# The second layer's gate computed in SBUF instead of in the PSUM tile of h

### What is the reference?

```python
def _moe2_ref(x, w_in, w_out, a, b):          # x 1536 x 512, w_in 512 x 2048, w_out 2048 x 512
    h = x @ w_in
    h2 = h * h
    h3 = h2 * h
    P = a[0] + a[1] * h + a[2] * h2 + a[3] * h3
    Q = 1.0 + np.abs(b[0]) * np.abs(h) + np.abs(b[1]) * h2
    g = P / (Q + 1e-06)
    return (g @ w_out).astype(np.float32)
```

### What was edited?

The reciprocal is written over denom and the ratio over numer, both in SBUF; the splits read numer. The waits follow the buffers. TensorE may overwrite an h tile once ScalarE has read it (h_read) instead of when its g_lo is made. ScalarE's next write of a denom buffer waits for the ratio instead of the inverse, its next write of a numer buffer for g_lo instead of the ratio, each of two tiles before. The reciprocal waits for denom_ready alone.

```diff
                     if layer == 1 and not (isinstance(c2, int) and c2 < 4):
-                        pe.wait_ge(g2_ready, c2 - 3)
+                        pe.wait_ge(h_read, c2 - 3)
...
                 if not (isinstance(u, int) and u < 2):
-                    act.wait_ge(inverse_ready, u - 1)
+                    act.wait_ge(ratio_ready, u - 1)
                 act.wait_ge(square_ready, u + 1)
                 act.activation(denom[:, r, :], h_sq[:, :], ACT.Identity, scale=ab_sb[:, 7:8],
                                bias=ab_sb[:, 8:9]).then_inc(denom_square, 1)
                 if not (isinstance(u, int) and u < 2):
-                    act.wait_ge(ratio_ready, u - 1)
+                    act.wait_ge(g2_ready, u - 1)
                 act.activation(numer[:, r, :], ph, ACT.Identity, scale=ab_sb[:, 3:4],
                                bias=ab_sb[:, 2:3]).then_inc(line_ready, 1)
...
-                act.activation(g_hi[:, m % 2, :], ps_h_at(1, m), ACT.Copy).then_inc(g2_hi_ready, 1)
+                act.activation(g_hi[:, m % 2, :], numer[:, m % 2, :], ACT.Copy).then_inc(g2_hi_ready, 1)
...
                 dve.wait_ge(denom_ready, MC * blk + (m + 1))
-                dve.wait_ge(h_read, MC * blk + (m + 1))
-                dve.reciprocal(ps_h_at(1, m), denom[:, r, :]).then_inc(inverse_ready, 1)
+                dve.reciprocal(denom[:, r, :], denom[:, r, :]).then_inc(inverse_ready, 1)
...
-                dve.tensor_tensor(ps_h_at(1, m), numer[:, r, :], ps_h_at(1, m), ALU.mult).then_inc(ratio_ready, 1)
+                dve.tensor_tensor(numer[:, r, :], numer[:, r, :], denom[:, r, :], ALU.mult).then_inc(ratio_ready, 1)
...
-                dve.tensor_tensor(g_lo[:, r, :], ps_h_at(1, m), g_hi[:, r, :].bitcast(F32),
+                dve.tensor_tensor(g_lo[:, r, :], numer[:, r, :], g_hi[:, r, :].bitcast(F32),
                                   ALU.subtract).then_inc(g2_ready, 1)
```

### What did one profiled run look like?

How to read it: one execution, slowest core, us unless ns; L and a number is a source line. 1 busy time by engine, 2 the same in 40 slices (tenths; PEclk the granted TensorE clock), 3 DMA queues, 4 the chain that set the end, 5 groups by cost and what they waited for, 6 DMA issues and landing times.

```text
span 680.1 us, 9581 instructions
## 1 busy us (share of the span) xinstructions
PE 641.2 (94%) x3072; PEld 512.6 (75%) x3072; DVE 488.9 (72%) x778; ACT 320.5 (47%) x660; POOL 270.5 (40%) x225
## 2 busy tenths in 40 slices
PE   4775999999999999999999998999999999999995
PEld 3554777777777777778888886788877888878883
DVE  8998666666567666654544559888869888598883
ACT  4774333333223333332111156666667666676661
POOL 4659300000000000000444469577748766586771
PEclk8886999999999999999999999899999999999998
DMA  6674111110101011001122320000010000100001
GB/s 209 190 202 140 38 29 27 38 46 27 28 5 50 27 27 43 21 0 62 63 93 101 107 72 0 1 1 0 1 62 0 0 0 0 62 1 0 1 1 65
DMA packets 38933, 31.29 MB, mean 46 GB/s; under 512 B 9008, under 2 KB 33264, under 8 KB 38896
## 3 DMA queue, kind: packets, MB, share of 16 engines
q1 hardware_dynamic: 38896, 30.83, 15.0%
HBM read 27.67 MB, written 3.15 MB: 45 GB/s over the span
## 4 chain that ended last, share of the span: by engine, by line
PE 80%; DVE 11%; POOL 3%; issue 3%; ACT 2%; DMA 0%; SPq 0%; DVEq 0%; ACTq 0%; POOLq 0%
PE ps_h L543 27%; PE ps_y L566 19%; PE ps_y L568 17%; PE ps_s L543 4%; PE ps_s L489 4%; PE ps_o L543 4%; PE ps_o L515 3%; PE ps_o L504 2%; DVE rowmax L891 2%; DVE prob L911 2%; DVE xy_raw L911 2%; DVE prob L885 1%; POOL numer L1167 1%; POOL numer L1170 1%; POOL denom L1165 1%
## 5 line engine op out<-in xcount | busy, mean ns | idle before, releaser
L1158 POOL TENSOR_TENSOR win_lo<-stage,win_hi 128x1024 fp32r<-128x1024 f32 x8 | 19.2, 2401 | 274.2 <-DVE win_hi L934 274.2
L543 PE MATMUL ps_h<-xy_hi,win_hi 128*128 (+1 forms) x288 | 119.0, 413 | 0.7 <-DVE xy_lo L923 0.7
L543 PE MATMUL ps_h<-xy_lo,win_hi 128*128 (+1 forms) x288 | 112.9, 392 | 0.0
L543 PE MATMUL ps_h<-xy_hi,win_lo 128*128 (+1 forms) x288 | 112.7, 391 | 0.0
L958 DVE RECIPROCAL ps_h<-denom 128x512 f32<-128x512 f32 x24 | 80.6, 3360 | 18.8 <-POOL denom L1165 18.5
L685 ACT ACTIVATE g_hi<-g 128x512 fp32r<-128x512 f32 x48 | 30.3, 631 | 134.9 <-PE ps_y L566 128.9
L1165 POOL TENSOR_TENSOR denom<-denom,q_abs 128x512 f32<-128x512 f32 x48 | 62.9, 1311 | 74.7 <-ACT denom L705 74.7
L568 PE MATMUL ps_y<-wout_hi,g_hi 128*128 128x512 f32 x192 | 76.8, 400 | 7.9 <-DVE g_lo L970 7.9
L566 PE MATMUL ps_y<-g_hi,wout_hi 128*128 128x512 f32 x192 | 80.8, 421 | 0.0
L951 DVE TENSOR_TENSOR g_lo<-g,g_hi 128x512 fp32r<-128x512 f32 x48 | 33.2, 692 | 66.0 <-ACT g_hi L685 66.0
L568 PE MATMUL ps_y<-wout_hi,g_lo 128*128 128x512 f32 x192 | 76.0, 396 | 0.0
(11 more groups left out here) (140 smaller groups left out, 1292.1 us busy)
## 6 DMA issues: line engine op xcount, KB each, us to landing
stage<-in_w_in SPq DMA_DIRECT2D x8, 512.0 KB, 3.4
stage<-in_w_out SPq DMA_DIRECT2D x8, 512.0 KB, 3.3
qT<-in_q SPq DMA_DIRECT2D x48, 64.0 KB, 2.5
kT<-in_k SPq DMA_DIRECT2D x24, 128.0 KB, 2.4
vv<-in_v SPq DMA_DIRECT2D x24, 128.0 KB, 2.2
out<-xy_raw SPq DMA_DIRECT2D x12, 256.0 KB, 2.2
xy_raw<-in_w_in SPq DMA_DIRECT2D x4, 512.0 KB, 4.6
xy_raw<-in_w_out SPq DMA_DIRECT2D x4, 512.0 KB, 4.5
```

The costliest lines, as they stand in the source:

```text
L543: mm = pe.matmul(ps_h_at(layer, m), w[:, kc, cut], x[:, blk, kc, :], start=(kc == 0 and n == 0), stop=(kc == KC - 1 and n == 2))
```

### What were the times without the change?

| quantity | before |
|---|---|
| time, median of 3 (lowest to highest) | 681.86 us (680.96 to 681.91) |
| profiled execution | 681.86 us, span 680.1 us |
| busy share of the span: PE, DVE, ACT, POOL | 94%, 72%, 47%, 40% |
| PE busy in 470 to 500 us, second layer | 30.00 of 30 us, granted clock 1.00 |
| PE busy in 410 to 420 and 420 to 430 us, change of layer | 8.71 and 7.88 of 10 us, granted clock 1.00 and 0.83 |
| reciprocal, 128x512 | 3360 ns |
| g_lo of the first layer, 128x512, all operands in SBUF | 692 ns |
| g_lo and ratio of the second layer, 128x512 | 674 and 684 ns |
| GpSimd's three operations of a tile | 1311, 1288, 1297 ns |

### What was predicted before the run?

TensorE was taken to bound the second layer at 5.44 us a tile, gate steps mattering only at its five g_lo waits. 681.9 + 1.3 + 1.0 + 0.3 = 684.5, less some for overlaps: 684.0 us, range 681.3 to 686.8.

### Faster or slower?

The edit cost 0.67% of the run time.

| quantity | before | after |
|---|---|---|
| time, median of 6 (lowest to highest) | 681.88 us (680.96 to 683.50) | 686.37 us (685.32 to 688.78) |
| ratio of the times, 95% interval | | 1.0067 (1.0050 to 1.0085) |
| profiled execution, span | 681.86, 680.1 us | 685.47, 683.7 us |
| busy share: PE, DVE, ACT, POOL | 94%, 72%, 47%, 40% | 94%, 77%, 48%, 45% |
| DVE busy in 444 to 499 us | | 55.00 of 55 us |

The changed kernel is 4.5 us slower. Groups of instructions of the changed kernel from 400 us on: busy us, mean ns of one, and idle time before with its releaser.

The account below looks back on a forecast made before the run.

Parts of the forecast that it names:

- A gate step matters only where TensorE already waits for g_lo, which is at five places: Second layer: five waits, 7.9 us in all, at the change of layer, two block borders and tail; VectorE has 0.90 us slack.
- The prediction's warning that GpSimd's work per tile could pass 5.44 us: Worse case: a reciprocal with an SBUF result also slows GpSimd, whose 3.9 us per tile could pass 5.44.
- Two SBUF operands collide with GpSimd: Ratio and split, all operands in SBUF while GpSimd works: contention of about 0.5 us for each overlapped pair.
- The sum, 1.3 us at the change of layer, 1.0 at the borders, 0.3 in the tail: Collision costs on the path, added to 681.9 us: 684.5 us, less some for overlaps moved apart, 684.0 us.
- ScalarE's new wait for g_lo is harmless: Numer waits for the earlier split: steady about 0.1 us, hidden by GpSimd's product; catch-up 1 to 5 us, covered by TensorE slack.
- The reciprocal's dropped wait gives nothing: VectorE's reciprocal: its dropped wait for h_read never ended last, since GpSimd's denominator released it; no gain.
- TensorE's looser wait gives nothing: TensorE's h wait asked for a tile whose output product it had already issued, so loosening it gains nothing.

### Why the time was right and the sum behind it was not

**The main cause.** The changed kernel took 686.37 us against 681.88. Its ratio (VectorE's product of numer with the reciprocal) and its split (the subtraction to g_lo) read two SBUF operands each, and in these traces such a VectorE operation and a GpSimd operation on SBUF exclude each other: the later one does its work after the end of the earlier one. In 40 of the 48 tiles GpSimd's denominator is held 0.4 us by the split, ratio 1.1 us by the denominator, and GpSimd's product 0.45 us by ratio. The loop GpSimd denominator, GpSimd product, ScalarE square, absolute value and denominator ran at 4.67 us a tile where the gate caught up after a block border. It should now take 4.67 + 0.38 + 0.45 = 5.50 us, and 5.50 was measured. VectorE, with 3.26 us from reciprocal to split, 0.55 to ratio and 1.69 to the next reciprocal, together 5.50 us, is just as full. TensorE's tile is 5.44 us. With the split reading one operand from PSUM, TensorE's old wait put back, and the rest of the gate as changed, the pace was 5.12 us and the kernel took 681.71 us (0.9995 of before, 0.9980 to 1.0009). ScalarE's new wait, numer for the g_lo of two tiles before, is not the cause: that run kept it. A run without it, which kept two SBUF inputs in both products by writing ratio into g_lo's buffer, took 694.82 us.

**Where the loss is.** The lead is the time from the end of a tile's g_lo to TensorE's first matmul with it, and 0.06 us a tile looks like nothing. In the profiled pair TensorE falls behind by 0.85 us in the second block and by 0.62 us in the third, and is 1.29 us late at tile 44 of 0 to 47. The larger part is in the tail. Before, g_lo was 3.3 us ahead of TensorE there; now 0.1. When no more h matmuls lie between the y matmuls, that lead is what TensorE would have lived on: the y of the last tile but one starts 4.62 us later (671.60 against 666.98), 1.29 + 3.33. From there the kernel before lost 1.6 us more. Its last 24 matmuls took 7.4 us, for after a wait of 2.0 us some of them started 0.43 us apart instead of 0.23 (granted clock 0.50 in 668.6 to 671.5 us, the lower of the two levels, 1.2 GHz). In the changed kernel they took 5.7 us: there the slow stretch fell on the y matmuls of the tile before (0.50 in 666.2 to 668.8 us), of which TensorE had a wait of 1.07 us to spare. From the start of the last matmul to the end it was 0.6 us longer in the changed kernel; in the eight traces this piece lasts 6.0 to 6.8 us without a pattern. So 4.62 - 1.6 + 0.6 = 3.6 us, the difference of the profiled pair. The medians differ by 4.5 us; how the clock fell in the executions that were not profiled isn't known.

**Step by step.** *A gate step matters only where TensorE already waits for g_lo, which is at five places.* This is the step that failed. It read 0.90 us of slack for VectorE in the steady stretch and priced collisions at those places alone. It didn't ask for the new period of the loop, with all three collisions of a tile in it. At 5.50 us a tile that has no slack left beside 5.44, and a period above TensorE's acts in every tile. The prediction's warning that GpSimd's work per tile could pass 5.44 us was of the right kind, but for another reason, a reciprocal that slows GpSimd. GpSimd's sum beside the reciprocal still took 1.29 us, and its three operations come to 4.70 us a tile; what passed 5.44 is the loop through ScalarE.

*Two SBUF operands collide with GpSimd.* Right, and from few rows of the kernel before. But the size was misread. VectorE's wout_lo (2.20 us at 419.91) and GpSimd's sum (1.62 us at 419.40) were taken as one pair that shares, at 0.5 us for each overlapped pair. The rows on either side show turns:

```profile
418.62 1.25 DVE L934 CAST wout_hi<-stage 128x1024 fp32r<-128x1024 f32 x1
421.45 1.80 POOL L1165 TENSOR_TENSOR denom<-denom,q_abs 128x512 f32<-128x512 f32 x1 [0.43 <-ACT denom L705]
```

The sum was held by the cast, and not by wout_lo: it ends 1.15 us after the cast does, near its own 1.29 us. Then wout_lo ends 1.09 us after the sum, and the denominator 1.14 us after wout_lo. So the later operation waits for the end of the earlier one, and in the changed kernel ratio grew by 1.1 us (0.68 to 1.77). The Trainium skill says so in "SBUF — State Buffer", section "SBUF: two separate sides": the port pair that VectorE and GpSimd share is an exclusive lock held for the whole instruction, taken also by a VectorE operation with two SBUF inputs against a GpSimd operation that reads SBUF, and the loser fully blocks. The traces agree: half a ratio, issued behind the denominator, still took 1.50 us against 0.41 alone, and ended 0.28 us after it.

*The sum, 1.3 us at the change of layer, 1.0 at the borders, 0.3 in the tail.* In the profiled pair none of the three terms reaches the end as priced. At the change of layer the collisions were there: the splits of tiles 0 and 1 took 1.73 and 1.19 us instead of 0.69 and 0.67, and the y of tiles 1 and 2 started 2.15 and 1.53 us late, near the 1.3 us of the sum. Yet tile 3 was not late (-0.09 us). In the kernel before, the matmuls at the lower level of the clock (granted 0.50 in 426.6 to 429.1 us, after a wait of 2.1 us) were those of tile 2 and delayed tile 3; in the changed kernel they were those of tile 1 (0.50 in 420.4 to 423.0 us, after a wait of 3.1 us), and TensorE had to wait for tile 2's g_lo anyway. In the run that changed only ScalarE's two waits the granted clock stayed at 1.00 there, and tile 3 gained the same 1.6 us on tile 2. The run with the split reading PSUM was 2.5 us late at tile 1 and 0.3 us at tile 3, and its median shows no loss. Whether the clock evens this out in every execution isn't known. At the two borders themselves nothing was lost, between the borders and up to the tail 1.5 us, and in the tail 3.3 us, less the 1.6 us of the clock. The forecast of 684.0 us came from too few places and was 2.4 us short. That its range, up to 686.8, still held the time, by 0.4 us, is luck and no support for the sum.

*ScalarE's new wait for g_lo is harmless.* True of this kernel, but only one of the two reasons given holds. ScalarE's two new waits alone, put into the kernel before, cost 4.8 us (686.82 against 682.05 us), since there the reciprocal writes over h in PSUM and must wait for ScalarE's last read: split, numer, p_low, reciprocal, split is then a loop of 5.53 us. The change drops that wait of the reciprocal. In the catch-up stretch of the changed kernel ScalarE does wait, about 0.7 us a tile and 2.9 us at most, not the 1 to 5 us that were expected, and numer ends at 516.91, 0.3 us before GpSimd's product starts. So GpSimd's work hides it, which is the reason that the prediction gave for the steady stretch. The other reason, TensorE's slack in the catch-up stretches, is gone: the lead there is 0.1 us.

*The reciprocal's dropped wait gives nothing.* True against the kernel before, where its trace shows every wait of a reciprocal ended by the denominator, false within the change: with the reciprocal put back into PSUM and ScalarE's new wait kept the kernel took 712.99 us, at 6.08 to 6.17 us a tile.

*TensorE's looser wait gives nothing.* No run tests it alone; the run with the split reading PSUM put the old wait back and lost nothing by it.

### What carries over to other kernels?

When a buffer moves from PSUM to SBUF, look at every VectorE operation that then has two SBUF inputs, and at what GpSimd runs beside it; price it as the wait for the end of the other engine's operation, once in each direction. Then add up the period of each loop between the engines and compare it with the bounding engine's period, since slack that is read from a steady stretch says nothing once the loop is longer. A lead that an off-path engine has built up is capital: it is spent at block borders and in the tail, and a pace only 1% too slow keeps it from being built.

### What did the runs show of the hardware that was not expected?

- The exclusion goes by inputs, not by result. Ratio with two SBUF inputs and a PSUM result took up to 1.72 us beside GpSimd; with one PSUM input and an SBUF result 0.68 us. The reciprocal, one SBUF input and 3.34 us long, ran beside GpSimd's sum with p_low without holding it (1.29 us).
- A time in the profile holds this wait: an operation is shown busy while it waits for the other engine's, so VectorE of the changed kernel showed 55.00 us busy of 55 in 444 to 499 us, of which about 1.1 us of each 5.50 was waiting.
- With ScalarE's long wait gone and ratio written into g_lo's buffer the same operations fell into a slower order of turns in the first block (6.12 us a tile) and the usual one in the other two (5.50 us). What chose between them was not tried. TensorE fell 7.8 us further behind from tile 3 to tile 16 of that run than in the changed kernel.
